# Window scores in four corners of the array, and a new order of the windows' steps

## The edit

- The scores of a pair of heads go to all four 64x64 corners of the array (two halves of contraction by two halves of the output partitions) in place of two on the diagonal; `heads()` gives the order. Each half of the contraction writes a bank of its own. Probabilities and masks are laid out by half to suit, in the first units (`scores`, `mask_max`, `turn_prob`, `mix`) as in the windows. A first unit that holds an edge window is masked in four operations, before in two.
- The lags grow from 1, 2, 3, 6, 7 to 2, 3, 4, 8, 9 products, and windows of block 1 stand exactly three products apart, as those of block 0 did. A window's scores so stand directly behind the mixing of an earlier window and not behind the turning of one; a turning stands alone.
- Scores now share a bank with the turning and mixing of others (columns 256 up of banks 6 and 7, or of 0 and 1), so waits are added: scores for the last copied turn, turning and the copy of the mixed output for the last masking. The mixed output is copied one product later.
- The sums of weights in block 0 move by one product, and still follow a division.

```diff
-    if b == 0 and k >= 2 and (k - 2) % 6 == 0 and JOBS0 + (k - 2) // 6 < 2 * PB:
-        return JOBS0 + (k - 2) // 6
+    if b == 0 and k >= 3 and (k - 3) % 6 == 0 and JOBS0 + (k - 3) // 6 < 2 * PB:
+        return JOBS0 + (k - 3) // 6
...
-    return 5 + 3 * v if b == 0 else 10 + 46 * v // (BW - 1)
+    return 5 + 3 * v if b == 0 else 10 + 3 * v
...
-EXP_LAG, SUM_LAG, DIV_LAG, TURN_LAG, MIX_LAG = 1, 2, 3, 6, 7
+EXP_LAG, SUM_LAG, DIV_LAG, TURN_LAG, MIX_LAG = 2, 3, 4, 8, 9
 LATE = 48
+def passed(b, k, lag):
+    return BW * b + sum(window_at(b, v) + lag <= k for v in range(BW))
...
+def heads():
+    for g in range(PAIRS // 2):
+        for e, h in ((0, 0), (1, 1), (1, 0), (0, 1)):
+            yield 2 * g + e, h, PAIRS // 2 * h + g
 
...
-        ws_ps, wo_ps = [bank[6], bank[0]], [bank[7], bank[1]]
+        w_ps, wo_ps = [ps67, ps01], [bank[7], bank[1]]
+        WS = PAIRS * QB
...
-                    for n in range(PAIRS):
-                        for h in range(0, 128, D):
-                            q0 = QW * n
-                            c0 = N * w + KEYS * n
-                            mm = pe.matmul(s_ps[u % 2][h:h + QB, c0:c0 + KEYS],
-                                           qk_sb[h:h + D, u % QR, w, q0:q0 + QB],
-                                           qk_sb[h:h + D, u % QR, w, q0 + QB:q0 + QW], start=True, stop=True)
+                    for n, half, at in heads():
+                        h, r0, q0 = D * half, QB * (n % 2), QW * n
+                        c0 = N * half + KEYS * (PAIRS // 2 * w + at % (PAIRS // 2))
+                        mm = pe.matmul(s_ps[u % 2][r0:r0 + QB, c0:c0 + KEYS],
+                                       qk_sb[h:h + D, u % QR, w, q0:q0 + QB],
+                                       qk_sb[h:h + D, u % QR, w, q0 + QB:q0 + QW], start=True, stop=True)
...
             def window_scores(b, v, k):
 
                 pe.wait_ge(wqk_in[v % 2], 16 * (v // 2 + 1))
                 pe.wait_ge(w_masked, v)
+                pe.wait_ge(w_probT, passed(b, k, TURN_LAG))
                 if v % BW == 0 and b > 0:
                     pe.wait_ge(y_taken[4], 2 * b)
                 if k >= LATE:
                     pe.wait_ge(g21_ready, PB * b + PB - 1)
-                for n in range(PAIRS):
-                    for h in range(0, 128, D):
-                        q0 = QW * n
-                        mm = pe.matmul(ws_ps[k >= LATE][h:h + QB, KEYS * n:KEYS * n + KEYS], wqk[h:h + D, v % 2, q0:q0 + QB],
-                                       wqk[h:h + D, v % 2, q0 + QB:q0 + QW], start=True, stop=True)
+                    pe.wait_ge(h12_ready, PB * b + PB - 1)
+                for n, half, at in heads():
+                    h, r0, q0 = D * half, QB * (n % 2), QW * n
+                    c0 = N * half + WS + KEYS * (at % (PAIRS // 2))
+                    mm = pe.matmul(w_ps[k >= LATE][r0:r0 + QB, c0:c0 + KEYS], wqk[h:h + D, v % 2, q0:q0 + QB],
+                                   wqk[h:h + D, v % 2, q0 + QB:q0 + QW], start=True, stop=True)
                 mm.then_inc(ws_done, 1)
 
             def window_turn(b, v, k):
                 pe.wait_ge(w_prob, v + 1)
                 pe.wait_ge(wx_taken, v)
+                pe.wait_ge(w_masked, passed(b, k - 1, 0))
                 if v % BW == 0 and b > 0:
                     pe.wait_ge(y_taken[4], 2 * b)
                 if k >= LATE:
                 if k >= LATE:
                     pe.wait_ge(h12_ready, PB * b + PB - 1)
                 for n in range(PAIRS):
-                    for h in range(0, 128, D):
+                    for half in range(2):
+                        h, r0 = D * half, QB * (n % 2)
                         c0 = 128 * n + h
                         mm = pe.matmul(wo_ps[k >= LATE][h:h + D, QB * n:QB * n + QB], wv[:, w % 2, c0:c0 + D],
-                                       wprobT[:, n, h:h + QB], start=True, stop=True)
+                                       wprobT[:, PAIRS // 2 * half + n // 2, r0:r0 + QB], start=True, stop=True)
                 mm.then_inc(wo_done, 1)
 
...
                 act.wait_ge(wo_done, v + 1)
+                k = window_at(b, v % BW) + MIX_LAG
+                act.wait_ge(w_masked, passed(b, k, 0))
...
-                for v in windows_due(b, k, MIX_LAG):
+                for v in windows_due(b, k, MIX_LAG + 1):
...
-                    for w, kind in enumerate(kinds):
-                        dve.scalar_tensor_tensor(
-                            out=p[:, w, :, :], in0=s[:, w, :].rearrange("p (n k) -> p n k", n=PAIRS), scalar=-SCALE,
-                            in1=mask[:, kind:kind + 1, :].to_broadcast([128, PAIRS, KEYS]),
-                            op0=ALU.mult, op1=ALU.add).then_inc(masked, 1)
+                    for half in range(2):
+                        for w, kind in enumerate(kinds):
+                            g = PAIRS // 2
+                            at = PAIRS * half + g * w
+                            dve.scalar_tensor_tensor(
+                                out=p[:, at:at + g, :], scalar=-SCALE,
+                                in0=s[:, half, KEYS * g * w:KEYS * g * w + KEYS * g].rearrange("p (n k) -> p n k", n=g),
+                                in1=mask[:, kind, :, :],
+                                op0=ALU.mult, op1=ALU.add).then_inc(masked, 1)
...
                 p = wprob[:, v % 3, :, :]
                 dve.scalar_tensor_tensor(
-                    out=p, in0=ws_ps[k >= LATE][:, 0:PAIRS * KEYS].rearrange("p (n k) -> p n k", n=PAIRS), scalar=SCALE,
-                    in1=mask[:, kind:kind + 1, :].to_broadcast([128, PAIRS, KEYS]),
+                    out=p.rearrange("p (h g) k -> p h g k", h=2), scalar=SCALE,
+                    in0=w_ps[k >= LATE].rearrange("p (h c) -> p h c", h=2)[:, :, WS:WS + PAIRS // 2 * KEYS]
+                    .rearrange("p h (g k) -> p h g k", g=PAIRS // 2),
+                    in1=mask[:, kind:kind + 1, :, :].to_broadcast([128, 2, PAIRS // 2, KEYS]),
                     op0=ALU.mult, op1=ALU.subtract).then_inc(w_masked, 1)
```

More of the change, by code:

```diff
@@ L261, in masks @@
 def masks(u):
-    return sum(2 if any(unit_kinds(n)) else 1 for n in range(u + 1))
+    return sum(4 if any(unit_kinds(n)) else 1 for n in range(u + 1))
+def heads():
+    for g in range(PAIRS // 2):
+        for e, h in ((0, 0), (1, 1), (1, 0), (0, 1)):
+            yield 2 * g + e, h, PAIRS // 2 * h + g
 def x_count(b):
@@ L317, in build @@
         ident = sb("ident", P + 128, [128, 128])
[L318 to L321, removed]
+        mask = sb("mask", P + 640, [128, 3, 2, KEYS])
+        nmax = sb("nmax", P + 2944, [128, PR, 2 * PAIRS])
+        prcp = sb("prcp", P + 3072, [128, PR, 2 * PAIRS])
+        rows = sb("rows", P + 3200, [128, PR, 2 * PAIRS])
         A = G
@@ L331, in build @@
         b11 = sb("b11", H, [128, 2, N])[:, :, :]
-        probe = sb("prob", A, [128, PR, 2, PAIRS, KEYS + 1])
-        prob = probe[:, :, :, :, 0:KEYS]
+        probe = sb("prob", A, [128, PR, 2 * PAIRS, KEYS + 1])
+        prob = probe[:, :, :, 0:KEYS]
         A += PR * 2 * PAIRS * (KEYS + 1) * 4
-        probT = sb("probT", A, [KEYS, 2, 2, PAIRS, 128])
+        probT = sb("probT", A, [KEYS, 2, 2 * PAIRS, 128])
         A += 2 * 2 * PAIRS * 128 * 4
-        mask0 = sb("mask0", A, [128, 2, PAIRS, KEYS])
+        mask0 = sb("mask0", A, [128, 2 * PAIRS, KEYS])
         assert A + 2 * PAIRS * KEYS * 4 <= H
@@ L684, in turn_prob @@
                     pe.wait_ge(probT_ready, u)
-                for w in range(2):
-                    for n in range(PAIRS):
-                        c0 = N * w + 128 * n
-                        mm = pe.transpose(t_ps[0:KEYS, c0:c0 + 128], prob[:, u % PR, w, n, :], ident[:, :])
+                for at in range(2 * PAIRS):
+                    mm = pe.transpose(t_ps[0:KEYS, 128 * at:128 * at + 128], prob[:, u % PR, at, :], ident[:, :])
                 mm.then_inc(pt_done, 1)
@@ L697, in mix @@
                     for n in range(PAIRS):
-                        for h in range(0, 128, D):
+                        for half in range(2):
+                            h, r0 = D * half, QB * (n % 2)
                             c0 = 128 * n + h
                             o0 = PAIRS * QB * w + QB * n
+                            at = PAIRS * half + PAIRS // 2 * w + n // 2
                             mm = pe.matmul(o_ps[u % 2][h:h + D, o0:o0 + QB], v_sb[:, u % VR, w, c0:c0 + D],
-                                           probT[:, u % 2, w, n, h:h + QB], start=True, stop=True)
+                                           probT[:, u % 2, at, r0:r0 + QB], start=True, stop=True)
                 mm.then_inc(pv_done, 1)
@@ L986, in normalize @@
                 pool.wait_ge(rcp_ready, u + 1)
-                p = prob[:, u % PR, :, :, :].rearrange("p w n k -> p (w n) k")
+                p = prob[:, u % PR, :, :]
                 pool.tensor_tensor(p, p, prcp[:, u % PR, :].unsqueeze(2).to_broadcast([128, 2 * PAIRS, KEYS]),
@@ L1058, in exps @@
```

(42 more changed lines are left out.)

## The computation

```python
for c in range(nc):                       # nc = 768 // 32
    q_c = q[:, :, c_start:c_end]
    k_full = np.concatenate([mem_k, k[:, :, l_start:r_end]], axis=2)
    v_full = np.concatenate([mem_v, v[:, :, l_start:r_end]], axis=2)
    scores = scale * np.matmul(q_c, k_full.transpose(0, 1, 3, 2))
    scores = scores - np.max(scores, axis=-1, keepdims=True)
    a = np.exp(scores)
    a = a / (np.sum(a, axis=-1, keepdims=True) + 1e-09)
    out[:, :, c_start:c_end] = np.matmul(a, v_full)
# x: (3072 tokens, 512); then, with w_in (512, 2048) and w_out (2048, 512) of each MLP,
h = x @ w_in;  x = (h - np.tanh(h)) @ w_out
h = x @ w_in2; y = (np.maximum(h, 0.0) + alpha * np.minimum(h, 0.0)) @ w_out2
```

## The kernel as it stood

| | |
|---|---|
| time, median of 3 runs | 1082.75 us |
| the profiled execution's own time | 1083.32 us |
| its span | 1081.4 us |
| TensorE (PE) busy | 1041.1 us, 96% |
| VectorE (DVE) busy | 845.3 us, 78% |
| ScalarE (ACT) busy | 713.0 us, 66% |
| GpSimd (POOL) busy | 501.6 us, 46% |
| share of PE in the chain that ended last | 80% |

### Profiler output for the unedited kernel

How to read it: one execution, slowest core, us unless ns; L and a number is a source line. 1 busy time by engine, 2 the same in 40 slices (tenths; PEclk the granted TensorE clock), 3 DMA queues, 4 the chain that set the end, 5 groups by cost and what they waited for, 6 DMA issues and landing times.

```text
span 1081.4 us, 18351 instructions
## 1 busy us (share of the span) xinstructions
PE 1041.1 (96%) x5760; PEld 837.0 (77%) x5760; DVE 845.3 (78%) x1288; ACT 713.0 (66%) x1354; POOL 501.6 (46%) x550
## 2 busy tenths in 40 slices
PE   5889999898999999999999999999899999999998
PEld 5767777677777788888878888866788888888886
DVE  5689888795888887777769588699578699488783
ACT  5766656493665667666677577595477596577763
POOL 5458886017877600699602656103655204555000
PEclk9899999999999999999999999999999999999999
DMA  9957777964877878476776433665433775433673
GB/s 328 321 172 232 234 239 240 286 183 144 270 232 239 261 228 267 118 247 214 246 247 199 156 98 99 195 199 168 157 106 98 227 235 160 155 95 117 193 212 103
DMA packets 191247, 214.12 MB, mean 198 GB/s; under 512 B 19120, under 2 KB 166576, under 8 KB 191152
## 3 DMA queue, kind: packets, MB, share of 16 engines
q1 hardware_dynamic: 191152, 212.95, 63.6%
HBM read 165.68 MB, written 46.14 MB: 196 GB/s over the span
## 4 chain that ended last, share of the span: by engine, by line
PE 80%; DVE 6%; POOL 4%; DMA 2%; ACT 2%; issue 1%; SPq 1%; ACTq 0%; DVEq 0%
PE ps L757 26%; PE ps L758 24%; PE ps L759 24%; POOL wr L1014 3%; PE ps L716 2%; DVE hl L1465 2%; PE ps L739 2%; PE ps L728 1%; DMA wraw<-w_scr 1%; DVE wr L1385 1%; DVE xraw L974 1%; DVE s L1454 1%; ACT hl L1198 1%; DMA wqk<-in_qk 0%; ACT yst L1209 0%
## 5 line engine op out<-in xcount | busy, mean ns | idle before, releaser
L1014 POOL TENSOR_TENSOR wr<-wraw,wr 128x256 fp32r<-128x256 f32 x376 | 356.8, 976 | 460.2 <-ACT wr L1124 458.7
L1465 DVE TENSOR_TENSOR hl<-s,hl 128x512 fp32r<-128x512 f32 x336 | 234.7, 713 | 66.8 <-ACT hl L1198 66.1
L757 PE MATMUL ps<-xs,wr 128*128 128x512 f32 x672 | 270.6, 403 | 9.6 <-POOL wr L1014 5.5
L757 PE MATMUL ps<-hl,wr 128*128 128x512 f32 x672 | 267.3, 398 | 9.8 <-DVE hl L1465 7.6
L758 PE MATMUL ps<-xs,wr 128*128 128x512 f32 x672 | 263.6, 392 | 0.0
L759 PE MATMUL ps<-xs,wr 128*128 128x512 f32 x672 | 263.5, 392 | 0.0
L759 PE MATMUL ps<-hl,wr 128*128 128x512 f32 x672 | 263.4, 392 | 0.0
L758 PE MATMUL ps<-hl,wr 128*128 128x512 f32 x672 | 263.1, 391 | 0.0
L1124 ACT CAST wr<-wraw 128x512 fp32r<-128x512 f32 (+1 forms) x356 | 207.0, 594 | 68.7 <-DMA wraw<-w_scr 50.5
L1198 ACT CAST hl<-s 128x512 fp32r<-128x512 f32 x336 | 201.5, 620 | 45.7 <-PE ps L759 42.6
L757 PEld LDWEIGHTS ps<-hl,wr 128*128 128x128 f32 x672 | 127.0, 189 | 48.5 <-issue 22.2
(11 more groups left out here) (71 smaller groups left out, 1111.1 us busy)
## 6 DMA issues: line engine op xcount, KB each, us to landing
wraw<-w_scr SPq DMA_DIRECT2D x384, 128.0 KB, 2.7
wraw<-in_w SPq DMA_DIRECT2D x288, 128.0 KB, 2.4
wr<-l_scr SPq DMA_DIRECT2D x192, 128.0 KB, 2.9
quarter<-in_w SPq DMA_DIRECT2D x32, 512.0 KB, 4.6
w_scr<-quarter SPq DMA_DIRECT2D x32, 512.0 KB, 4.2
l_scr<-wr SPq DMA_DIRECT2D x96, 128.0 KB, 2.2
wqk<-in_qk SPq DMA_DIRECT2D x32, 320.0 KB, 3.2
wv<-in_v SPq DMA_DIRECT2D x32, 192.0 KB, 3.3
```

The lines of the kernel that those rows point to most:

```text
L757: pe.matmul(ps, w_hi, x_hi_, start=first, stop=False, skip_group_check=True)
L1014: pool.tensor_tensor(wr[:, n % WR, LO, :], wraw[:, n % WR, LO, :], wr[:, n % WR, HI, :].bitcast(F32), ALU.subtract).then_inc(w_lo, 1)
L1465: dve.tensor_tensor(hl[:, m % HR, LO, :], src[:, :], hl[:, m % HR, HI, :].bitcast(F32), ALU.subtract).then_inc(g_lo, 1)
```

## Measured

The edit hardly moved the run time (-0.31%).

The changed kernel takes 1079.16 us (median of 20 runs, 1076.47 to 1082.13), the kernel before 1082.4 us in the same comparison (20 runs, 1080.01 to 1085.91). The ratio is 0.9969, with a 95% interval from 0.996 to 0.9978: faster by 0.3%, or 3.3 us, where 1072 us and a range from 1065 to 1079 had been forecast.

A forecast was written before the change was run, and what follows sets the result against it. The prediction took TensorE to bound the two window blocks. It summed 1082.75 - 6.5 (corners) - 4.5 (order) - 0.5 (first units) + 1 (new waits) to about 1072 us, range 1065 to 1079.

The forecast's parts named there:

- TensorE sets the pace, so a window costs what TensorE takes for it: Both blocks holding the 32 windows: TensorE, busy 250.71 of 260 us against VectorE's 215.19, was taken to set window cost.
- New waits, counted at 1 us, since longer lags give slack: Banks shared by scores, turning and mixing: new waits on TensorE and ScalarE, mostly given slack by longer lags, add 1 us.
- Four corners bring the scores to the mixing's pace, 6.5 us: Window scores: 16 records in each of 32 windows get 12 to 13 ns faster, limited then by weight loads; saves 6.5 us.
- Scores behind mixing save a return to the whole array, 4.5 us: Window order on TensorE: one return from corners to whole array less, 0.1 to 0.2 us per window; saves 4.5 us.
- The first units gain 0.5 us: First units, where GpSimd and ScalarE share in the pace: four corners for their scores save perhaps 0.5 us.
- The strongest way to a slower time: Shared banks make TensorE wait for VectorE about 0.1 us per window, corners and order bring nothing: 1086 us; slower 0.04.

## Afterwards

### Why the prediction missed the size

**The main cause of the outcome.** The change takes about 13.6 us of work off TensorE in the windows (66.2 to 52.6 us) and gives 9.1 us of it back, because turning and mixing now stand so close behind ScalarE's copies, and these behind gates that wait for VectorE's sums, that TensorE waits. Ahead of the turnings and mixings of the 32 windows TensorE idles 10.7 us, before 1.6; 8.9 of the 10.7 lead back to such a gate. Without VectorE's maximum, about 1.1 us less work per window for VectorE, the changed kernel idles 0.9 us there and takes 0.9858 of the time of the original; the same edit on the original gives 0.9975. So with VectorE relieved the change is worth 1.2% (0.9858 / 0.9975), some 12.7 us, and as it stands 0.3%, or 3.3 us. The difference, 9.4 us, agrees with the added idle time of 9.1 us; by the intervals of the ratios it is known to some 3.5 us (an estimate).

**TensorE sets the pace, so a window costs what TensorE takes for it.** True before the change; after it turnings and mixings wait for other engines, and a window costs 0.33 us more than TensorE's own steps (10.7 us over 32, before 1.6): this is the step that failed. TensorE was 96% busy in the stretch and VectorE 83%. The 83% was read as slack, but an average says nothing about the order. VectorE's five window operations come in one block of 2.3 us, in front of sums on which ScalarE's gates (the activation functions of the MLPs) wait, and behind those gates stand the copies that TensorE needs. In the old order the scores stood between a turning and its mixing, and the copy was ready 1.66 us early in the median; in the new one it is 0.25 us early.

**New waits, counted at 1 us, since longer lags give slack.** The mis-sized term: 9.1 us of idle time. Lags in products did grow, from 6 and 7 to 8 and 9, but the distance from turning to mixing stayed one product and lost the scores, 2.93 to 1.93 us. The longer lags gave slack to the division and the exponents only, which had hardly cost TensorE anything. With the new order alone, scores in two corners and no shared bank, the idle time was 6.3 us and the kernel took 1086.9 us, slower than before by 0.4%: half of the added idle time comes with the order alone, half with the corners and the shared banks together, which no run parted. Only 1.4 us of the idle time in the changed kernel were waits for the masking itself. Moving the copy of the mixed output one product earlier in ScalarE's list turned the waits of the turnings (5.5 to 0.4 us) into waits of the mixings (5.2 to 9.4) at the same time.

**Four corners bring the scores to the mixing's pace, 6.5 us.** Right in kind, too small, and the limit was misjudged: the mixing's pace of about 30 ns, put down to weight loads, does not bind the scores. Sixteen records take 0.49 us where they took 0.81. By their starts in the trace, they follow each other at 21 ns in the mean where they did at 42, and the mixing's at 31. After the first round over the corners in use, in two corners two records start within 6 ns and the next two 82 ns after the first of them; in four corners four start within 20 ns and the next four again 82 ns on. So a corner takes its next record no sooner than before, and twice as many work side by side. It is 0.32 us per window, 10 us of TensorE's time. The Trainium skill, page "TensorE: Matmul & The Clock Gate", section "Part 3: Packing small matmuls — row/col tiling", says that a weight load overlaps running matmuls only where it goes to another group of rows. That does not explain the gain: the scores changed the half of rows with each matmul in two corners too, at 42 ns, and no run here changed the rows alone.

**Scores behind mixing save a return to the whole array, 4.5 us.** Right: 1.88 us per window in the new order against 2.05 in the old, both with two corners, is 0.17 us per window. As some windows' scores stand alone, the sum over the 32 windows is 4.1 us (66.2 to 62.1). The lone turning hands over to the large products with no visible loss (0.35 us for four transposes), while from turning to corners the old order needed 0.52 for the same four. The Trainium skill, page "TensorEngine Tiling (Array Packing)", section "Tiling Modes", states that a change of the tiling mode drains the engine and a change of the tile does not. By that rule fewer changes of mode pay: a window has three in the new order and had four in the old. The traces agree, with 0.17 us.

**The first units gain 0.5 us.** Not seen. The first large product started at 47.9 and 48.6 us in the two traces with the first units in two corners, and between 47.5 and 49.8 us in the seven with four; the scatter is larger than the term. TensorE's wait for its very first load alone was 4.8 us in the trace before the change and 9.1 us in the one after it.

**The strongest way to a slower time** had named that the shared banks would make TensorE wait for VectorE, had put 0.1 us on a window and let corners and order bring nothing. TensorE does wait for VectorE, but mostly by another way, over the gates in ScalarE's list. The measured added wait is 0.28 us per window (9.1 us over 32), nearly three times as much, and it was paid for out of a gain of 0.42 (13.6 us over 32).

**What stays open.** Why the kernel with the new order and two corners took 4.4 us longer than the one before, when the steps of its windows with their idle time account for 1.1 us; how much of the idle time beyond 6.3 us comes from the shared banks and how much from TensorE's faster steps; and whether the changed places of the two copies bring about 1 us, which the intervals leave undecided.

### What to carry to other kernels

When steps of a chain that runs over several engines are moved within a fixed order, write down for each hand-over how long before its use the data was ready (here 1.66 us), and what stood between: a step that looks like plain work for the bottleneck engine may be what hides another engine's answer. An engine that is busy 83% can still answer late, if its work comes in blocks and others queue behind it; the test is to take work off it both before and after the change. Where two tenants share a bank, count the waits between them into the price: here the masking of one window ended TensorE's wait for another in 3 of 16 stretches.

### What the runs showed of the hardware

Small 64x64 matmuls of 32-bit data with 96 columns followed each other at 21 ns per record in all four corners, in two corners of the diagonal at 42 ns. So the second pair of corners doubled the pace, although each record has a weight load of its own: the rounds over the corners in use took the same 82 ns.
